# Token mixing: angles three tiles ahead, turns of x four ahead

**Profile.** The page is one execution under the profiler, slowest core; times in us unless marked ns, Lnnn a source line. Parts: engine busy times, 40 slices in busy tenths (PEclk is TensorE's granted clock), DMA queues, the critical chain, the costliest instruction groups (busy, mean ns, idle before and its releaser), DMA issues.

```text
span 640.6 us, 14183 instructions
## 1 busy us (share of the span) xinstructions
PE 622.4 (97%) x3984; PEld 535.9 (84%) x3984; DVE 412.5 (64%) x1026; ACT 293.1 (46%) x823; POOL 271.6 (42%) x340
## 2 busy tenths in 40 slices
PE   6999999998999999999999999999999999999995
PEld 4677777776788888888888888899899999999993
DVE  5788888887755366454644557869846647548550
ACT  6888898886433223232232324514334334334231
POOL 4877787782232213112131113455534534545420
PEclk9999999999999999999999999999999999999998
DMA  7678777774221242222511275321422021120011
GB/s 258 214 235 264 250 242 244 238 233 141 75 67 33 83 151 95 60 87 74 172 33 48 83 223 170 101 68 52 163 82 83 18 98 51 49 98 33 17 50 54
DMA packets 61337, 76.71 MB, mean 120 GB/s; under 512 B 4208, under 2 KB 41328, under 8 KB 61296
## 3 DMA queue, kind: packets, MB, share of 16 engines
q1 hardware_dynamic: 61296, 76.24, 37.0%
HBM read 51.06 MB, written 25.17 MB: 119 GB/s over the span
## 4 chain that ended last, share of the span: by engine, by line
PE 94%; issue 2%; DMA 1%; DVE 1%; POOL 1%; ACT 0%; POOLq 0%; SPq 0%; DVEq 0%
PE acc L1557 31%; PE ps_p L1606 19%; PE ps_th L1546 10%; PE ps_o L1646 10%; PE ps_s L542 8%; PE ps_y L598 7%; PE ps_t L565 3%; PE ps_t L570 2%; PE ps_o L614 2%; PE ps_x L1535 2%; DMA x_res<-xT_scratch 1%; PE ps_o L618 1%; POOL g_lo L1199 0%; DMA q_sb<-qT 0%; PE ps_t L548 0%
## 5 line engine op out<-in xcount | busy, mean ns | idle before, releaser
L1167 POOL TENSOR_TENSOR z_lo<-z_raw,z_hi 128x512 fp32r<-128x512 f32 x47 | 61.3, 1326 | 205.7 <-ACT z_hi L1244 205.7
L1557 PE MATMUL acc<-w2h,z_hi 128*128 128x512 f32 (+1 forms) x384 | 131.2, 342 | 0.0
L1557 PE MATMUL acc<-w2l,z_hi 128*128 128x512 f32 (+1 forms) x384 | 129.3, 337 | 0.0
L1557 PE MATMUL acc<-w2h,z_lo 128*128 128x512 f32 (+1 forms) x384 | 129.3, 337 | 0.0
L349 ACT ACTIVATE probs<-masked,neg_max 128x132 f32<-128x132 f32 (+1 forms) x192 | 79.9, 421 | 21.6 <-DVE neg_max L431 11.5
L1557 PEld LDWEIGHTS acc<-w2h,z_lo 128*128 128x128 f32 x384 | 72.8, 190 | 8.0
L1557 PEld LDWEIGHTS acc<-w2h,z_hi 128*128 128x128 f32 x384 | 72.8, 190 | 7.9
L1557 PEld LDWEIGHTS acc<-w2l,z_hi 128*128 128x128 f32 x384 | 72.9, 190 | 7.8
L1360 DVE TENSOR_TENSOR xT_lo<-ps_x,xT_hi 128x512 fp32r<-128x512 f32 x24 | 16.6, 690 | 77.8 <-ACT xT_hi L1228 77.8
L1199 POOL TENSOR_TENSOR g_lo<-g_raw,g_hi 128x384 fp32r<-128x384 f32 x32 | 32.5, 1015 | 71.4 <-ACT g_hi L1300 71.4
L1470 DVE SCALAR_TENSOR_TENSOR ps_g<-m_raw,conv_w,ps_g 128x384 f32<-128x384 f32 x112 | 62.0, 617 | 0.2
(11 more groups left out here) (106 smaller groups left out, 1495.6 us busy)
## 6 DMA issues: line engine op xcount, KB each, us to landing
v_sb<-vP SPq DMA_DIRECT2D x16, 384.0 KB, 5.0
x_scratch<-x_sb SPq DMA_DIRECT2D x16, 384.0 KB, 2.7
x_nat<-x_scratch SPq DMA_DIRECT2D x24, 256.0 KB, 2.8
xT_scratch<-xT_raw SPq DMA_DIRECT2D x24, 256.0 KB, 2.2
x_res<-xT_scratch SPq DMA_DIRECT2D x24, 256.0 KB, 3.1
uT_scratch<-u_sb SPq DMA_DIRECT2D x24, 256.0 KB, 2.8
uT<-uT_scratch SPq DMA_DIRECT2D x8, 768.0 KB, 4.4
out<-o_sb SPq DMA_DIRECT2D x24, 256.0 KB, 2.0
```

Of the source, the lines that this page charges most:

```text
L1167: nc.gpsimd.tensor_tensor(z_lo[s % ZR][:, part, :], z_raw[:, part, :], z_hi[s % ZR][:, part, :].bitcast(F32), ALU.subtract).then_inc(z_lo_ ...
L1557: last = nc.tensor.matmul(bank, l, r, start=first and s == 0 and m == 0 and a == 0, stop=s == T - 1 and m == 1 and a == 2, skip_group_chec ...
```

**Timings so far.**

| what | value |
|---|---|
| median of 3 runs | 643.22 us (641.9 to 644.23) |
| profiled execution: its time, and its span | 642.18 us, 640.6 us |
| TensorE matmul, busy in the span | 622.4 us (97%) |
| VectorE, ScalarE, GpSimd busy | 412.5, 293.1, 271.6 us |
| TensorE busy in 152.0 to 164.7 us | 10.73 us of 12.70 |
| TensorE busy in 176 to 440 us | 264.00 us of 264.00 |
| granted clock of TensorE, whole run | 0.996 |

**Task.**

```python
theta = x @ w_theta
zr, zi = x * np.cos(theta), x * np.sin(theta)
y = np.einsum('ts,bsd->btd', w_tok_r, zr) + np.einsum('ts,bsd->btd', w_tok_i, zi)
u = x + y
x2 = u + np.maximum(u @ w_ch, 0.0)
# then, of x2: gate = sigmoid(causal 5-tap convolution over tokens)
# out = (gate * (x2 @ w_val)) @ w_out
```

**Modification.** Three tiles' angles and four tiles' turns are made ahead of the loop, so the loop's parts are cut at another place: in the loop `theta` and `turn` stand behind `tokens`, and `add_x` stands ahead of the last tile's `xT` and `chain`. The angle product of tile 1 of the first batch goes to the bank of `acc[1]`, whose first sums then wait until it is read; the other angles stay in `ps_th`. In the handover the second angle product stands ahead of the last attention products, the first sine ahead of the last evacuation of y, and the products of x ahead of the last normalisation. On the SyncE queue the load of the next batch's last x tile stands ahead of the stores of u, the store of turned x of the next batch's third tile ahead of the loads for this batch's sums, and that of its fourth tile behind them.

```diff
@@ attention's block, scalar
             mix.sine_table()
+            mix.xT(0, 2)
+            mix.sine(0, 0)
             evac_y(PAIRS - 1, 2)
-            mix.xT(0, 2)
-            mix.sines(0, 0)
+            mix.cosine(0, 0)
             mix.z_parts(0, 0)
+            mix.xT(0, 3)
             mix.sines(0, 1)
             mix.z_parts(0, 1)
+            mix.sines(0, 2)
+            mix.z_parts(0, 2)
             mix.run()
@@ vector
             mix.xT(0, 2)
+            mix.z_parts(0, 0)
             normalise(PAIRS - 1, 1, IT - 1, False)
+            mix.cosine_lo(0, 0)
             mix.turns_out(0, 1)
-            mix.z_parts(0, 0)
-            mix.cosine_lo(0, 0)
             mix.angle(0, 1)
+            mix.xT(0, 3)
             mix.z_parts(0, 1)
+            mix.turns_out(0, 2)
+            mix.angle(0, 2)
+            mix.z_parts(0, 2)
             mix.run()
@@ tensor
             mix.turn(0, 1)
             mix.theta(0, 0)
+            mix.turn(0, 2)
+            mix.theta(0, 1)
             pv(PAIRS - 1, 1, 2, IT)
             turn_y(PAIRS - 1, 1, 1)
             turn_y(PAIRS - 1, 1, 2)
-            mix.turn(0, 2)
-            mix.theta(0, 1)
+            mix.theta(0, 2)
+            mix.turn(0, 3)
@@ mixing
+        def angle_bank(b, s):
+            return acc[1] if first_angle(b, s) == 1 else ps_th
+        def first_angle(b, s):
+            return s if isinstance(b, int) and b == 0 and s < 3 else None
@@ sync, token_body
                 if s > 0 and not last:
                     load_x(b + 1, s - 1)
+                if s == T - 1 and not last:
+                    load_x(b + 1, T - 1)
...
-                if s < T - 3:
-                    store_xT(b, s + 3)
-                elif not last:
-                    store_xT(b + 1, s + 3 - T)
+                if s < T - 4:
+                    store_xT(b, s + 4)
+                elif s < T - 1 and not last:
+                    store_xT(b + 1, s + 4 - T)
                 if s == T - 2:
                     for j in range(RR):
                         load_res(b, j)
...
             if not last:
-                load_x(b + 1, T - 1)
+                store_xT(b + 1, 3)
@@ vector, token_body (before xT and chain of the step; gpsimd and scalar shift alike)
+                if s == T - 1:
...
+                    for j in range(T):
...
+                        add_x(b, j)
+                if s < T - 4:
+                    xT(b, s + 4)
...
@@ tensor, theta
-            wait_count(pe, r_part_done, n)
+            wait_count(pe, r_part_done, n if first_angle(b, s) is None else n - 1)
+            bank = angle_bank(b, s)
@@ tensor, tokens
                 if s == 0:
                     pe.wait_ge(u_done, T * b + j + 1)
+                    if j == 1:
+                        pe.wait_ge(r_part_done, T * b + 2)
@@ tensor, token_body
-                if s < T - 2:
-                    theta(b, s + 2)
-                elif not last:
-                    theta(b + 1, s + 2 - T)
-                if s < T - 3:
-                    turn(b, s + 3)
-                elif not last:
-                    turn(b + 1, s + 3 - T)
                 if last and s == T - 1:
                     first_channels()
                 tokens(b, s)
+                if s < T - 3:
+                    theta(b, s + 3)
+                elif not last:
+                    theta(b + 1, s + 3 - T)
+                if s < T - 4:
+                    turn(b, s + 4)
+                elif not last:
+                    turn(b + 1, s + 4 - T)
```

More of the change, by code:

```diff
@@ L57 @@
 PoolMix = namedtuple("PoolMix", "constants chain run")
-ScalarMix = namedtuple("ScalarMix", "begin sine_table xT sines z_parts run")
+ScalarMix = namedtuple("ScalarMix", "begin sine_table xT sine cosine sines z_parts run")
 VectorMix = namedtuple("VectorMix", "begin xT turns_out angle z_parts cosine_lo run")
@@ L259, in _ @@
             mix.store_xT(0, 2)
+            mix.store_xT(0, 3)
             for s in range(2):
@@ L333, in _ @@
             mix.chain(0, 1)
+            mix.chain(0, 2)
             mix.run()
@@ L928, in mixing @@
         conv_w = own("conv_w", [P, CB, TAPS], SMALL_AT + 32)
+        table_out = own("table_out", [P, 1], SMALL_AT + 128)
         w_hi = w3h + [place(nc, tag + "w3_hi2", [P, CB, C], F32R, chain_at)]
@@ L1146, in begin @@
         def begin():
-            for t in range(3):
+            for t in range(4):
                 store_xT(0, t)
@@ L1172, in token_body @@
             for s in range(T):
-                if s < T - 2:
-                    chain(b, s + 2)
+                if s < T - 3:
+                    chain(b, s + 3)
                 elif not last:
-                    chain(b + 1, s + 2 - T)
+                    chain(b + 1, s + 3 - T)
         def lo_u(b, c):
@@ L1228, in xT, with sine @@
             nc.scalar.copy(xT_hi[s % XR][:], ps_x[:]).then_inc(xT_hi_done, 1)
-        def sines(b, s):
+        def sine(b, s):
             n = T * b + s
@@ L1234, in sines, with cosine @@
             nc.scalar.activation(sin_cos[:, 0, :], r_in[:], ACT.Sin).then_inc(sin_done, 1)
+        def cosine(b, s):
+            n = T * b + s
             act.wait_ge(abs_done, n + 1)
@@ L1237, in sines @@
                                  scale=-1.0).then_inc(cos_done, 1)
+        def sines(b, s):
+            sine(b, s)
+            cosine(b, s)
         def z_parts(b, s):
@@ L1258, in token_body @@
             for s in range(T):
+                if s < T - 4:
+                    xT(b, s + 4)
+                elif not last:
+                    xT(b + 1, s + 4 - T)
                 if s < T - 3:
-                    xT(b, s + 3)
+                    chain(b, s + 3)
                 elif not last:
-                    xT(b + 1, s + 3 - T)
-                if s < T - 2:
-                    chain(b, s + 2)
-                elif not last:
-                    chain(b + 1, s + 2 - T)
+                    chain(b + 1, s + 3 - T)
                 if last and s < len(W3_STEP):
@@ L1331, in sine_table @@
             act.wait_ge(const2, 1)
-            nc.scalar.activation(sin_cos[:, 0, 0:1], half_pi[:], ACT.Sin)
+            nc.scalar.activation(table_out[:], half_pi[:], ACT.Sin)
         def begin():
@@ L1337, in begin @@
             xT(0, 1)
+            xT(0, 2)
             sines(0, 0)
             z_parts(0, 0)
-            xT(0, 2)
+            xT(0, 3)
             chain(0, 1)
+            chain(0, 2)
         def run():
@@ L1351, in run @@
             channel_batches(act, channel_body)
-        return ScalarMix(begin, sine_table, xT, sines, z_parts, run)
+        return ScalarMix(begin, sine_table, xT, sine, cosine, sines, z_parts, run)
     def vector(dve):
@@ L1366, in turns_out @@
             dve.wait_ge(theta_done, n + 1)
-            nc.vector.tensor_scalar(k_big[:], ps_th[:], 1.0 / (2 * PI), ROUND, ALU.mult,
+            bank = angle_bank(b, s)
+            nc.vector.tensor_scalar(k_big[:], bank[:], 1.0 / (2 * PI), ROUND, ALU.mult,
                                     ALU.add).then_inc(k_big_done, 1)
@@ L1371, in turns_out @@
             dve.wait_ge(k_int_done, n + 1)
-            nc.vector.scalar_tensor_tensor(out=r_part[:], in0=k_int[:], scalar=-TWO_PI_HI, in1=ps_th[:],
+            nc.vector.scalar_tensor_tensor(out=r_part[:], in0=k_int[:], scalar=-TWO_PI_HI, in1=bank[:],
                                            op0=ALU.mult, op1=ALU.add).then_inc(r_part_done, 1)
@@ L1429, in token_body @@
             for s in range(T):
+                if s == T - 1:
+                    if last:
+                        dve.wait_ge(conv_in, 16)
+                        dve.wait_ge(halo_zero, 1)
+                        relu_conv(0, 0)
+                    for j in range(T):
+                        if last and j < CB:
+                            gated(0, 0, j)
+                        add_x(b, j)
+                if s < T - 4:
+                    xT(b, s + 4)
+                elif not last:
+                    xT(b + 1, s + 4 - T)
                 if s < T - 3:
-                    xT(b, s + 3)
+                    chain(b, s + 3)
                 elif not last:
-                    xT(b + 1, s + 3 - T)
-                if s < T - 2:
-                    chain(b, s + 2)
-                elif not last:
-                    chain(b + 1, s + 2 - T)
+                    chain(b + 1, s + 3 - T)
                 if last and s < len(W3_STEP):
@@ L1440, in token_body @@
                         split_w3(j)
[L1441 to L1448, removed]
         def relu_add(b, c, k):
@@ L1545, in theta @@
                 for a, (l, r) in enumerate(split_passes(x, (w2h[:, cols], w2l[:, cols]))):
-                    last = nc.tensor.matmul(ps_th[:], l, r, start=k == 0 and a == 0,
+                    last = nc.tensor.matmul(bank[:], l, r, start=k == 0 and a == 0,
                                             stop=k == CB - 1 and a == 2)
@@ L1664, in begin @@
             theta(0, 1)
+            theta(0, 2)
+            turn(0, 3)
```

**Effect.** Change in run time: -0.41%.

The changed kernel takes 639.98 us (median of 5 runs, 639.62 to 641.08) against 642.98 us before (5 runs, 641.90 to 644.23): ratio 0.9959, 95% interval 0.9943 to 0.9974, so between 1.7 and 3.7 us faster. (The ratios given here are estimated from the single runs; they differ a little from the quotient of the medians, here 0.9953.) In the two profiled executions the span fell from 640.6 to 638.2 us, by 2.4 us.

A forecast was written before the change was run, and what follows sets the result against it. The prediction took TensorE to bound the kernel where the change acts. It took 2.0 us for the bank's wait plus 0.1 us for the restart off 643.2 us, giving 641.1 us, range 639.7 to 642.5 us.

The forecast's parts named there:

- the restart: Handover, TensorE after its wait: 0.34 us to the next matmul instead of 0.23 goes too, about 0.1 us gained.
- The loop is the same stream: Token sums' loop: beyond the first tiles each engine's order of compute instructions stays as it was, so nothing is won.
- the bank's wait: Handover: the third angle product's 1.97 us wait for VectorE to empty the single angle bank goes, about 2.0 us gained.
- z as a condition that should be met: Ahead of tile 0's sums near 162.5 us: their inputs should be there, GpSimd's subtraction ending near 161.4.
- The sum: Handover gain shifting everything later: 2.0 + 0.1 = 2.1 us, giving 641.1 us; faster 0.52, within 0.3% 0.44.
- The loads for the residual: Loop: x loads go out a step later, three with about 6 us before the first addition; TensorE waits for none.
- The feared wait for the banks at the batch boundaries: Late loads hold the next sums by one or two 1.8 us waits at three boundaries; two give 651.9 us; slower 0.04.

The follow-up runs named there:

- the bank alone: Whole change with the second angle product in acc[1], but each engine's handover order as before: 643.68 us against 642.36 us for the kernel before, ratio 1.0008.
- the loop and the queue alone: Changed kernel with the earlier handover order and a single angle bank, keeping the loop's new cut and SyncE queue order: 642.10 us against 642.36 us before, ratio 0.9991.
- the order alone: Whole change with its new handover order, but all angle products in the one bank ps_th: 648.73 us, ratio 1.0087 to the kernel before.

**Why the prediction was right, and which step was short.**

- **The size and the place.** The prediction had 2.1 us less, 641.1 us, all of it in the handover from attention to the token sums. Measured were 639.98 against 642.98 us (ratio 0.9959, interval 0.9943 to 0.9974), inside its range of 639.7 to 642.5 us. In the traces the stretch from the first angle product to the first sums shrank from 13.45 to 11.23 us: the wait's 1.97 us and 0.25 us besides, where the prediction had 0.1 us for the restart. The span fell from 640.6 to 638.2 us.
- **The loop is the same stream.** It was argued that angles of tile s+3 behind the sums of s are the same order as angles of s+2 ahead of them, so that nothing is won there. With the loop's new cut and the new queue order, but the handover of before, the kernel took 642.10 against 642.36 us (ratio 0.9991, interval 0.9977 to 1.0006), and from first to last sum 275.3 us as against 275.2. The cut serves only to put the third angle product outside the loop, where its wait can be one read-out shorter.
- **The main cause.** In the kernel before two things ended together ahead of the first sums. The third angle product waited 1.97 us for VectorE to read the second angles out of the single angle bank; and z of the first tile (x times sine and cosine, split into two parts, which the sums read) was complete at 164.53 us, 0.14 us before the sums began at 164.67. The change lifts both. The second bank takes away the first; VectorE's new order, with the products of x and the subtraction ahead of the second read-out, has z complete at 161.85 us, ahead of the sums at 162.35. With the bank alone TensorE waits the same 2.0 us, now for z, and the kernel takes 643.68 against 642.36 us (ratio 1.0008, interval 0.9995 to 1.0021). With the new order of all engines but a single bank it waits 6.0 us for the bank and takes 648.73 us. With the bank and VectorE's order, and nothing else of the new handover, it takes 640.30 against 642.02 us (ratio 0.9967, interval 0.9953 to 0.9981).
- **The step that was short.** The prediction counted the gain as the bank's wait plus the quicker restart after it, 2.0 + 0.1 us, and treated z as a condition that should be met. It worked out z for the kernel after, but never for the kernel before, where z was as late as the bank. The sum came out right because the diff moved the products too; by the same sum the bank alone would have given 2.1 us, and it gave nothing. For z after, its 161.4 us was the end of GpSimd's half of the subtraction (measured 161.30); VectorE's half, which it left out, ended at 161.85 us, and 0.50 us remained.
- **The loads for the residual.** The first three went out 9.4 us later (222.8 instead of 213.4 us). They had 4.6 us before the first addition at 227.4 us, not the 6 us forecast, and TensorE still waited for none of it, as forecast. With these loads put back ahead of the store the kernel took 639.78 us, the same. The feared wait for the banks at the batch boundaries didn't come.
- **What the sum left out.** A wait of 2 us can cost more than itself, as the clock may fall after it. In the profile of the run with the bank alone, eight matmuls after a wait of 2.04 us started 0.43 us apart instead of 0.23 at a granted clock of 0.50, the lower of the two levels (1.2 GHz): 1.6 us. The profile of the kernel before shows 1.00 after its wait of 1.97 us. But of 22 runs of the kernel before, 12 lie at 642.5 us or less (median 641.70) and 10 above (median 643.42), the upper ones with a granted clock over the run of 0.994 to 0.996, the lower ones with 0.996 to 0.999. The difference of 1.7 us is about the price of that stretch. The 12 runs of the changed kernel and of its twin with the loads put back stay between 639.32 and 641.08 us; of 10 runs with the bank and VectorE's order, one took 642.05 us. So the change may also take away this occasional price. It isn't shown: no profile of the kernel before caught it, in 13 later runs of that kernel (7 and 6 on either side) one of the upper ones had a clock of 0.998, and the figure over the run also takes in its end, after the last matmul, where the profile of the kernel before reads 0.50 from 636 us on.
- **3.0 or 2.4 us.** The medians of the first comparison differ by 3.0 us, the traces by 2.4. Four of the five runs of the kernel before fell above 642.5 us there. Against the median of the 22 runs, 642.36 us, the changed kernel is 2.4 us faster, as in the traces.

The Trainium skill, in "TensorE: Matmul & The Clock Gate" (section "What's actually happening"), says that TensorE's clock is gated to half when it has been idle and that the watch over this isn't tied to the kernel's start. On idling the traces agree as far as they go: both falls looked at here came with a wait, of 2.04 and of 4.34 us. But two other waits, of 1.97 and 2.06 us, left the clock at 1.00; whether that is because the watch isn't tied to the kernel's start, no run here shows.

**What to carry to other kernels.**

When a wait is to be taken away, work out what else would have held the engine: read, in the kernel before, when every other input of the next instruction was complete. Here the bank's wait and z ended so close together that the sums followed z by 0.14 us; such limits must be lifted together, and a diff that does both shouldn't be credited to its more visible half. A loop whose parts are cut at another place is compared as a stream, engine by engine; if the stream is the same, only the ends count.

**What the runs showed of the hardware.**

- TensorE's clock after short waits: 1.00 after 1.97 us (kernel before) and after 2.06 us (the loop and the queue alone), 0.50 after 2.04 us (the bank alone) and after 4.34 us (the order alone). The wait's length alone didn't decide it at 2 us. With the bank alone the clock was still 1.00 when the matmuls began again at 165.32 us and until 165.5 us, and 0.64 in the half microsecond after; in the wait of 4.34 us, from 161.46 to 165.80 us, it fell before the wait had ended (0.65 from 164 to 165 us).
- VectorE's subtraction `z_lo` took 1.28 us in the kernel before and 1.02 us after. GpSimd's own `z_lo` ran beside it and ended at 163.99 and at 161.30 us; VectorE's ended 0.54 and 0.55 us later in the two kernels (164.53 and 161.85), though it had begun 0.55 us after GpSimd's in the one and 0.83 us after it in the other. The same holds with the bank alone (164.64 and 165.18 us) and with the bank and VectorE's order (161.49 and 162.03 us). So it seems to have done its work once GpSimd's had ended. The Trainium skill, in "SBUF — State Buffer" (section "SBUF: two separate sides"), calls the port pair that VectorE and GpSimd share "an **exclusive lock**, not a bandwidth split"; the four traces agree. By this reading z of the first tile was complete when GpSimd was done plus 0.55 us, and moving only VectorE's subtraction forward, still beside GpSimd's, wouldn't have brought it earlier; no run tried that.
